# Attention rewritten: last tiles of two heads merged, and every product's banks laid out anew

**Profile.** The page is one execution under the profiler, slowest core; times in us unless marked ns, Lnnn a source line. Parts: engine busy times, 40 slices in busy tenths (PEclk is TensorE's granted clock), DMA queues, the critical chain, the costliest instruction groups (busy, mean ns, idle before and its releaser), DMA issues.

```text
span 1151.9 us, 18091 instructions
## 1 busy us (share of the span) xinstructions
PE 1022.0 (89%) x5815; PEld 799.3 (69%) x5816; DVE 469.6 (41%) x1271; ACT 329.7 (29%) x862; POOL 340.8 (30%) x514
## 2 busy tenths in 40 slices
PE   3898988889830499999999999799999999999998
PEld 2556665556520388888788887598888888888887
DVE  3665656566443345445444454452212112121111
ACT  1655655566502413222231000451111111111110
POOL 2635453544206646554664000442001000000000
PEclk9999989999955699999999999799999999999999
DMA  5234534353707745454553133501002001100100
GB/s 135 70 84 106 122 69 115 76 127 82 283 13 262 237 138 171 154 165 130 167 172 112 38 125 117 187 1 55 1 1 73 1 1 43 31 1 0 38 1 36
DMA packets 112691, 107.65 MB, mean 93 GB/s; under 512 B 63134, under 2 KB 73670, under 8 KB 112622
## 3 DMA queue, kind: packets, MB, share of 16 engines
q1 hardware_dynamic: 91278, 63.39, 19.0%
q10 hardware_dynamic: 18432, 33.56, 9.7%
q0 software_dynamic: 2912, 9.81, 2.6%
HBM read 77.97 MB, written 23.52 MB: 88 GB/s over the span
## 4 chain that ended last, share of the span: by engine, by line
PE 64%; POOL 2%; DMA 1%; DVE 1%; issue 1%; ACT 0%; POOLq 0%
PE ps_hm L1373 18%; PE ps_ym L1389 13%; PE ps_h L1071 12%; PE ps_y L1086 12%; PE ps_z L1389 4%; PE ps_t L1107 2%; POOL xs_dram L783 2%; PE ps_z L1092 2%; PE ps_x L1055 1%; PE ps_ut L1359 1%; PE ps_u L1350 0%; DMA xs<-xs_dram 0%; DMA xs_dram<-x_rows,slot_tok 0%; DMA x<-ys_dram,slot_flat 0%; DVE x L1255 0%
## 5 line engine op out<-in xcount | busy, mean ns | idle before, releaser
L1273 DVE SCALAR_TENSOR_TENSOR hT_lo<-ps_hm,hT_hi 128x512 fp32r<-128x512 f32 (+1 forms) x80 | 51.1, 638 | 254.5 <-ACT hT_hi L1328 254.5
L230 POOL TENSOR_SCALAR bias<-cum_bc,cum_i 128x128 f32<-128x128 f32 (+4 forms) x160 | 91.8, 574 | 139.5 <-issue 128.6
L1328 ACT ACTIVATE hT_hi<-ps_hm 128x512 fp32r<-128x512 f32 (+1 forms) x80 | 44.4, 556 | 299.8 <-PE ps_hm L1373 299.7
L1373 PE MATMUL ps_hm<-uT_hi,wa_hi 128*128 128x512 f32 (+1 forms) x320 | 120.6, 377 | 1.4 <-DVE uT_lo L1247 1.4
L1373 PE MATMUL ps_hm<-uT_hi,wa_lo 128*128 128x512 f32 (+1 forms) x320 | 119.7, 374 | 0.0
L1373 PE MATMUL ps_hm<-uT_lo,wa_hi 128*128 128x512 f32 (+1 forms) x320 | 119.6, 374 | 0.0
L256 ACT ACTIVATE probs<-probs,negmax 128x128 f32<-128x128 f32 (+4 forms) x160 | 95.4, 598 | 30.4 <-DVE negmax L326 21.8
L1195 POOL DMA_INDIRECT x<-ys_dram,slot_flat x18 | 17.1, 949 | 293.7 <-DMA out_y<-x 184.8
L1071 PE MATMUL ps_h<-xwa_hi,xT_hi 128*128 x200 | 90.5, 453 | 4.4 <-issue 4.4
L326 DVE CUSTOM_DVE_ANT_0 probs<-bias,ps_s 128x128 f32<-128x128 f32 (+4 forms) x160 | 78.4, 524 | 31.1 <-PE ps_s L467 22.2
L884 POOL TENSOR_TENSOR xwa_lo<-xw_raw,xwa_hi 128x512 fp32r<-128x512 f32 x56 | 71.5, 1290 | 57.8 <-ACT xwa_hi L925 57.3
(11 more groups left out here) (192 smaller groups left out, 1924.5 us busy)
## 6 DMA issues: line engine op xcount, KB each, us to landing
xw_raw<-in_w ACTq DMA_DIRECT2D x128, 256.0 KB, 3.1
cum_bc<-cum_dram SPq DMA_DIRECT2D x32, 288.0 KB, 4.3
xs_dram<-zero SPq DMA_DIRECT2D x1, 6900.0 KB, 24.1
xs<-xs_dram SPq DMA_DIRECT2D x25, 276.0 KB, 3.7
ys_dram<-ys SPq DMA_DIRECT2D x25, 256.0 KB, 2.3
x_rows<-x_pair SPq DMA_DIRECT2D x16, 320.0 KB, 5.3
out_y<-x SPq DMA_DIRECT2D x18, 256.0 KB, 2.2
q_raw<-in_q SPq DMA_DIRECT2D x32, 128.0 KB, 4.2
```

What stands on the lines that cost most here:

```text
L230: nc.gpsimd.tensor_scalar(bias[h][0:r, DOFF[t]:DOFF[t] + w], cum_bc[n][0:r, h, 0:w], -1.0, cum_i[n][0:r, t, h:h + 1], ALU.mult, ALU.add).t ...
L1273: nc.vector.scalar_tensor_tensor(hT_lo[g % RING][:, 0:w], ps_h[g % 2][:, 0:w], 0.0, hT_hi[g % RING][:, 0:w], ALU.max, ALU.subtract).then_i ...
L1328: nc.scalar.activation(hT_hi[g % RING][:, 0:w], ps_h[g % 2][:, 0:w], ACT.Relu).then_inc(h_hi_done, 1)
L1373: ins = nc.tensor.matmul(ps_h[g % 2][:, 0:w], wp[:, c, P * m:P * (m + 1)], up[:, c, 0:w], start=(j == 0), stop=(j == len(products) - 1))
```

**Starting point.**

| | us |
|---|---|
| median of 3 runs | 1154.62 |
| the profiled execution: its time, its span | 1153.81, 1151.9 |
| TensorE busy from 20 to 320 us, granted clock | 261.81, 0.97 |
| from 100 to 200 us, busy: TensorE, VectorE, ScalarE, GpSimd | 87.98, 59.79, 57.72, 42.72 |
| from 200 to 300 us, busy: TensorE, VectorE, ScalarE, GpSimd | 89.16, 60.15, 60.66, 51.18 |
| TensorE busy from 320 to 370 us (routing), granted clock | 8.38, 0.50 |
| turning x's last 64 rows (`ps_m<-ident,x_pair 64*128`), 16 transposes, busy | 4.3 |
| turning of q and k, all forms, busy: 12.4 + 11.4 + 4.4 + 3.6 | 31.8 |
| logits' products, both forms, busy: 17.7 + 4.6 | 22.3 |

**Task.**

```python
# 4 batches, 8 heads, 576 positions, head size 64
scores = q @ k.T / 8
cum = cumsum(maximum(s, 0))
scores = where(causal, -1e9, scores + minimum(-(cum[:, None] - cum[None, :]), 0))
attn = exp(scores - max(scores)); attn /= sum(attn) + 1e-9
x = heads side by side of attn @ v                 # (4, 576, 512)
logits, gate = x @ w_gate, sigmoid(x @ w_local)    # 8 experts; a token keeps the last expert when gate >= 0.5
x = p[e] * (relu(x @ w1[e]) @ w2[e])               # one expert for each token
u = x + (x.T @ U @ V).T
out = u + relu(u @ w_ch1) @ w_ch2
```

**Patch.** Attention is written anew, as straight code without parity. What it does:

- The last tile (64 rows) of both heads stands in one tile of 128 partitions, head 0 in the lower half and head 1 in the upper: one exponential, one read with bias, five transposes of 128 rows instead of ten of 64. The bias's diagonal of that tile is a mask that is added.
- Scores lie in two slots of two banks each, so 576 columns fit and the last 64 are no separate use of `ps_m`. q and k of the next pair are turned in slot 1, both at once, at step 3. The last tile uses slot 0, as the tile before it does.
- Values (`ps_v`) and turned rows (`ps_r`) have a bank each; `ps_r` also takes the last rows of q and k, and the logits.
- The logits come from `oT`, the values ahead of scaling, which is kept for a whole pair in two buffers, with the gates' weights split by head (zero for the other head's rows). VectorE multiplies by the reciprocal sums, and a reduction adds a batch's parts. The turning of x and its eviction are gone.
- The lags are 2, 4, 5 and 6 tiles instead of 2 and 3.
- Loads: q and k of pair 0 come ahead of the running sums; the sums of pair 0 come first after these; q, k and sums of pair i + 2 are issued ahead of v and of the store. U goes to `x_rows` by DMA rather than by GpSimd copies. VectorE's clearing of buffers stands behind the cumulative sum.

```diff
+T_LAG, V_LAG, O_LAG, L_LAG = 2, 4, 5, 6
+TILES = PAIRS * NT
+SLOT_OF = [1, 0, 1, 0, 0]
+QK_SLOT = 1
...
+    ps_s = [banks(f"ps_s{n}", 2) for n in range(2)]
+    ps_p = banks("ps_p", 2)
+    ps_v, ps_r = banks("ps_v", 1), banks("ps_r", 1)
...
+            load_qk(0)
...
+            load_cum(0)
+            load_qk(1)
+            load_v(0)
+            load_cum(1)
+            load_v(1)
+            for i in range(PAIRS):
+                if i + 2 < PAIRS:
+                    load_qk(i + 2)
+                    load_cum(i + 2)
+                if i == 0:
+                    for b in range(BATCH):
+                        sp.dma_start(x_rows[:, b, 0:END, UCOL:UCOL + RANK], U[0:FULL, :].rearrange("(t p) r -> p t r", p=P)).then_inc(u_in, 16)
+                        sp.dma_start(x_rows[0:LAST, b, END, UCOL:UCOL + RANK], U[FULL:SEQ, :]).then_inc(u_in, 16)
+                if 1 <= i and i + 1 < PAIRS:
+                    load_v(i + 1)
...
+                diag = out[rows, at:KEYS[t]]
+                if t < END:
+                    nc.gpsimd.affine_select(out=diag, in_=diag, pattern=[[-1, P]], compare_op=ALU.is_ge, fill=masked,
+                                            base=0, channel_multiplier=1).then_inc(bias_done, 1)
+                else:
+                    nc.gpsimd.tensor_tensor(diag, diag, end_mask[rows, :], ALU.add).then_inc(bias_done, 1)
...
+            for g in range(TILES + V_LAG):
+                if g >= V_LAG:
+                    evict_values(*divmod(g - V_LAG, NT))
+                if T_LAG <= g < TILES + T_LAG:
+                    evict_probs(*divmod(g - T_LAG, NT))
+                if g < TILES:
+                    exp(*divmod(g, NT))
...
+            def scores_with_bias(i, t):
+                for h in rows_of(t):
+                    k = 2 * (NT * i + t) + (2 if t == END else h + 1)
+                    dve.wait_ge(scores_done, k)
+                    dve.wait_ge(bias_done, k)
+                    if i:
+                        dve.wait_ge(p_ps, nth(i - 1, t, h))
+                    out, b = (probs_end, bias_end) if t == END else (probs[h][t], bias[h][t])
+                    nc.vector.tensor_tensor_reduce(
+                        out=out[:, :], in0=b[:, :], in1=ps_s[SLOT_OF[t]][:, BANK * h:BANK * h + KEYS[t]], scale=1.0, scalar=BIG,
+                        op0=ALU.add, op1=ALU.min, accum_out=negmax[:, i % 2, t, h:h + 1]).then_inc(biased, 1)
+
+            def evict_qk(i):
+                n = i % 2
+                dve.wait_ge(qk_ps, 2 * i + 1)
+                nc.vector.tensor_scalar(qT[n][:, 0:FULL], ps_s[QK_SLOT][:, 0:BANK], -HD ** -0.5, None, ALU.mult).then_inc(qk_out, 1)
+                dve.wait_ge(qk_end_ps, i + 1)
+                nc.vector.tensor_scalar(qT[n][:, FULL:SEQ], ps_r[:, 0:LAST], -HD ** -0.5, None, ALU.mult)
+                nc.vector.tensor_copy(kT[n][:, FULL:SEQ], ps_r[:, LAST:2 * LAST]).then_inc(qk_end_out, 1)
+                dve.wait_ge(qk_ps, 2 * i + 2)
+                nc.vector.tensor_copy(kT[n][:, 0:FULL], ps_s[QK_SLOT][:, BANK:2 * BANK]).then_inc(qk_out, 1)
...
+                nc.vector.tensor_tensor(x_pair[n][0:r, t, :].rearrange("p (h d) -> p h d", h=2),
+                                        ps_r[0:r, 0:P].rearrange("p (h d) -> p h d", h=2),
+                                        rsum[0:r, n, t, :].unsqueeze(2).to_broadcast([r, 2, HD]), ALU.mult).then_inc(normed, 1)
...
+                for j, (r, a, b) in enumerate(((P, 0, END), (LAST, END, NT))):
+                    ins = nc.vector.tensor_tensor(
+                        parts[0:r, a:b, :, 2 * c:2 * c + 2].rearrange("p t g h -> p t h g"),
+                        ps_r[0:r, 2 * GATES * a:2 * GATES * b].rearrange("p (t h g) -> p t h g", h=2, g=GATES),
+                        rsum[0:r, i % 2, a:b, :].unsqueeze(3).to_broadcast([r, b - a, 2, GATES]), ALU.mult)
+                    ins.then_inc(l_out, 1)
...
+            def turn_qk(i):
+                n = i % 2
+                pe.wait_ge(qk_in[n], 96 * (i // 2 + 1))
+                if i:
+                    pe.wait_ge(biased, nth(i - 1, 2, 1))
+                for m, src in enumerate((q_raw[n], k_raw[n])):
+                    for t in range(END):
+                        ins = nc.tensor.transpose(ps_s[QK_SLOT][:, BANK * m + P * t:BANK * m + P * (t + 1)], src[:, t, :], ident)
+                    ins.then_inc(qk_ps, 1)
+                if i >= 2:
+                    pe.wait_ge(normed, NT * (i - 2) + 3)
+                for m, src in enumerate((q_raw[n], k_raw[n])):
+                    ins = nc.tensor.transpose(ps_r[:, LAST * m:LAST * (m + 1)], src[0:LAST, END, :], ident[0:LAST, 0:LAST])
+                ins.then_inc(qk_end_ps, 1)
+
+            def scores(i, t):
+                n, ps = i % 2, ps_s[SLOT_OF[t]]
+                if t == 0:
+                    pe.wait_ge(qk_out, 2 * (i + 1))
+                elif t == 1 and i:
+                    pe.wait_ge(biased, nth(i - 1, END, 0))
+                elif t >= 2:
+                    pe.wait_ge(biased, nth(i, t - 2 if t < END else 3, 1))
+                head = [slice(HD * h, HD * (h + 1)) for h in range(2)]
+                if t < END:
+                    for h in range(2):
+                        nc.tensor.matmul(ps[:, BANK * h:BANK * h + KEYS[t]], qT[n][head[h], P * t:P * (t + 1)], kT[n][head[h], 0:KEYS[t]],
+                                         start=True, stop=True).then_inc(scores_done, 1)
+                else:
+                    pe.wait_ge(qk_end_out, i + 1)
+                    for h in range(2):
+                        nc.tensor.matmul(ps[head[h], 0:BANK], qT[n][head[h], FULL:SEQ], kT[n][head[h], 0:BANK], start=True, stop=True)
+                    for h in range(2):
+                        nc.tensor.matmul(ps[head[h], BANK:SEQ], qT[n][head[h], FULL:SEQ], kT[n][head[h], BANK:SEQ],
+                                         start=True, stop=True).then_inc(scores_done, 1)
+
...
+            def turn_probs(i, t):
+                for h in rows_of(t):
+                    pe.wait_ge(exp_done, nth(i, t, h))
+                    if t == END:
+                        pe.wait_ge(p_out, nth(i, END - 1, 1))
+                    elif t:
+                        pe.wait_ge(p_out, nth(i, t - 1, h))
+                    elif i:
+                        pe.wait_ge(p_out, nth(i - 1, END, 0))
...
+                        ins = nc.tensor.transpose(ps_p[0:kr, BANK * h + P * j:BANK * h + P * (j + 1)], src[:, P * j:P * j + kr], ident)
+                    ins.then_inc(p_ps, 1)
...
+                pe.wait_ge(v_out, g + 1)
+                if t == 1 and i:
+                    pe.wait_ge(l_out, 2 * i)
+                elif t == 3 and i + 2 < PAIRS:
+                    pe.wait_ge(qk_end_out, i + 3)
+                elif g:
+                    pe.wait_ge(normed, g)
+                nc.tensor.transpose(ps_r[0:ROWS[t], 0:P], oT[i % 2][:, P * t:P * t + ROWS[t]], ident).then_inc(o_ps, 1)
...
+                pe.wait_ge(v_out, NT * (i + 1))
+                pe.wait_ge(normed, min(NT * (i + 1) + 1, TILES))
+                pe.wait_ge(wg_done, 2)
                 for t in range(NT):
+                    ins = nc.tensor.matmul(ps_r[0:ROWS[t], 2 * GATES * t:2 * GATES * (t + 1)], oT[i % 2][:, P * t:P * t + ROWS[t]],
+                                           wg_split[:, i % PPB, :, :], start=True, stop=True)
...
+            for g in range(TILES + L_LAG):
+                i, t = divmod(g, NT)
+                if g < TILES:
+                    scores(i, t)
+                    if t == 3 and i + 1 < PAIRS:
+                        turn_qk(i + 1)
+                if V_LAG <= g < TILES + V_LAG:
+                    weighted_values(*divmod(g - V_LAG, NT))
+                if O_LAG <= g < TILES + O_LAG:
+                    output_rows(*divmod(g - O_LAG, NT))
+                if T_LAG <= g < TILES + T_LAG:
+                    turn_probs(*divmod(g - T_LAG, NT))
+                if t == 0 and i >= 2:
+                    part_logits(i - 2)
```

More of the change, by code:

```diff
@@ L127, in attention @@
[L127 to L140, removed]
@@ new lines, in attention @@
+    ps_p = banks("ps_p", 2)
+    ps_v, ps_r = banks("ps_v", 1), banks("ps_r", 1)
+    s_in, cum_out, wg_in, u_in = sem("s_in"), sem("cum_out"), sem("wg_in"), sem("u_in")
+    qk_in, v_in, cb_in, x_out = ([sem(f"{x}{n}") for n in range(2)] for x in ("qk_in", "v_in", "cb_in", "x_out"))
+    zeroed, relued, cum_done, cumT_ps, cumT_done = (sem(x) for x in ("zeroed", "relued", "cum_done", "cumT_ps", "cumT_done"))
+    wg_zeroed, wg_done, mask_done = sem("wg_zeroed"), sem("wg_done"), sem("mask_done")
@@ new lines, in attention @@
+    mask_link = sem("mask_link")
+    qk_ps, qk_out, qk_end_ps, qk_end_out = sem("qk_ps"), sem("qk_out"), sem("qk_end_ps"), sem("qk_end_out")
+    scores_done, bias_raw, bias_done, biased, exp_done = (sem(x) for x in ("scores_done", "bias_raw", "bias_done", "biased", "exp_done"))
```

(190 more changed lines are left out.)

383 lines of the change are left out of this document (123 added, 260 removed).

**Forecast.** TensorE was taken to bound attention. Work removed (27 us) and waits removed (20 + 5 + 7) made 59 us; less 8 us of new waits, about 51 off 1154.6 gave 1103 us, range 1088 to 1120.

**After the run.** Change in run time: -5.7%.

The changed kernel takes 1090.55 us (median of 4 runs, 1088.99 to 1092.07) against 1156.69 us before: a ratio of 0.9433 with a 95% interval of 0.9384 to 0.9481, 66 us less. The forecast was 1103 us in a range of 1088 to 1120. The profiled span is 1087.8 us against 1151.9, 64.1 less.

The account below looks back on a forecast made before the run.

Parts of the forecast that it names:

- TensorE's queue bounds the stage: Attention, ending at about 320 us: TensorE is busy 261.8 of 300 us, so shortening its queue should shorten the stage.
- The turning of x goes, 15 us of work and 5 of waiting: TensorE in attention: x transposes go, 10.5 and 4.3 us of work, plus the 5.2 us wait behind xT's eviction.
- The merged last tile saves 6.4 us and the last 64 columns 6: TensorE: 160 transposes become 80 of full size, 19.1 to 12.7 us; last score columns go from 10.4 to about 4.
- About 20 us of waits for q and k go: TensorE in attention: it stands 22.7 us for q and k; loads issued over a pair earlier should remove about 20.
- The start gives 7 us, as the sums land earlier for GpSimd: Kernel start: sums loaded ahead of the second pair's rows and v; some 7 of GpSimd's 10.8 us should go.
- New waits cost 0.1 us in each of 80 steps, 8 us: Attention's tile steps: new waits for VectorE's reading, scaling and the bank shared with logits, charged 8 us in all.
- the 0.9 us for each that was feared (1168 us): Rival: one-bank handovers cost 0.9 us in each of 80 steps, 72 us, ending at 1168; slower overall had chance 0.03.

**Why the prediction was right, and where its sizes were off.**

The kernel became 66 us faster (1156.7 to 1090.6, ratio 0.943), where 51 were forecast. The main cause is that TensorE, which sets attention's length, got less to do and almost nothing to wait for: its busy time to the end of attention fell from 265.1 to 235.3 us and its idle time from 54.6 to 18.2, and attention ended 66.2 us earlier.

The mechanism was right and its size too small by 15 us. As an estimate, three parts make up 16 of them: 6.8 us of the clock, which the forecast left out; 4.0 us of the old waits for ScalarE, which it left out too; and 5.5 us of new waits that it charged and that didn't come. Step by step:

- "TensorE's queue bounds the stage": right. It was busy 88% of the steady part and is now busy 98% of it. Taking waits from it (q and k loaded early in the old kernel, attention ends 20.3 us earlier) and then work (x not turned, 18.1 more) moved the end, and 6.2 us put back at the very start came out as 6.4 at the end.
- "The turning of x goes, 15 us of work and 5 of waiting": right. With it left out of the old kernel, whose q and k came early, attention ended 18.1 us sooner.
- "The merged last tile saves 6.4 us and the last 64 columns 6": about right, 5.1 and 5.9 by the rows (19.1 to 14.0, and 10.4 to 4.5), not tested by a run of their own.
- "About 20 us of waits for q and k go": right in size, 20.5 went in the old kernel when the q and k loads alone were moved ahead. The reason given, the earlier issue, is only one way to it. With the q and k loads put back behind v and the store in the changed kernel, TensorE waited for them once, 1.4 us at 35.7, and a pair took 14.78 us against 14.77. Turning q and k at the fourth step of the pair is enough in the steady rounds; that run took 1097.5 us, with attention ending 2.6 us later. What was missed is the clock. At waits of 1.3 to 3.0 us the granted clock stood at 1.2 GHz for some 3 to 7 us, and without them the same instructions of TensorE took 6.8 us less. The Trainium skill, "TensorE: Matmul & The Clock Gate", Part 1, says that the clock follows how busy the array has lately been; the trace agrees, with a granted clock of 0.96 from 26 to 250 us before and 1.00 after.
- "The start gives 7 us, as the sums land earlier for GpSimd": right in size, 6.4 with the start of the old kernel put back. The wait that was to shrink, GpSimd's 10.8 us for the sums, still shows 10.4, as GpSimd now begins to wait earlier. What moved is its end, from 20.95 to 14.95 us, and TensorE's first scores, from 20.5 to 13.1, for which q and k also come ahead of the sums. Which of the two loads gives the 6.4 us wasn't separated.
- "New waits cost 0.1 us in each of 80 steps, 8 us": this term was too large. Few came: 2.5 us, 14 waits of 0.2, in 224 us. Other products of the same step run while a one-bank handover is done, so the 0.9 us for each that was feared (1168 us) is far off. The forecast looked at the new waits and not at the old small ones, those for ScalarE's copies of the turned probabilities: 4.0 us in the old kernel, 11.5 with q and k early, 13.3 with x not turned either, none in the changed kernel. With the values three tiles late instead of four in the changed kernel, it took 1104.1 us, 13.5 more, and 4.8 us of these waits were there. So the new layout took most of them and the fourth tile the rest. The waits for the bank of the turned rows grew from 2.5 to 9.6 us in that run, and this was the larger part of its loss.
- Routing gave 3.7 us back, as its first product stands 7.5 us behind attention's last instead of 3.75. The last store of rows is now issued close to the end, where the old kernel still turned x (with x not turned in the old kernel the distance was 5.9 us); that the end of the block waits for it is argued from the order of the code, not shown.

In a table, by the end of attention in the traces:

| kernel | ends at, us | step |
|---|---|---|
| before | 319.74 | |
| q and k loaded early | 299.45 | -20.3 |
| and x not turned | 281.34 | -18.1 |
| the whole change | 253.49 | -27.9 |

Of the last step, the start is 6.4 (measured by undoing it) and the last tile with its 64 columns 11.9 (from rows: 5.1, and 10.4 + 0.9 of waits down to 4.5). About 9.6 is left for the later values and the separate banks; the kernel without x's turning still had 13.3 us of waits for ScalarE. The changed kernel with the values a tile earlier had 4.8 of them. What the banks alone give, with all else as before, no run shows.

**What to carry to other kernels.**

Where one engine is near 90% busy, add its waits up as carefully as its work: here they were the larger half, and waiting cost TensorE a second time through its clock (6.8 us). When one wait is removed, look for what stood hidden behind it; moving the loads alone gained 20 us, not 28, as the next wait grew from 4.0 to 11.5. Whoever makes a stage later must look at what stands in the same load queue behind that stage's buffer: with v released a tile later and the running sums queued behind its load, the whole gain was lost (1180 us).

**What the runs showed that was not expected.**

- TensorE's clock fell to 1.2 GHz behind waits as short as 1.26 us, and stayed there for under 4 us (0.50 from 56 to 58 us, 1.00 again from 60). But another wait of 1.25 us, ahead of the product at 128.9, left it at 1.00, and so did one of 1.42 us at 35.7 us in the changed kernel with late q and k. What tells them apart stays open. About half of TensorE's busy time in the changed kernel's attention is transposes, and with no waits the clock stays at 1.00 through them.
- The order in one load queue was worth over 80 us: with v's load ahead of the sums', and q and k behind the store, the kernel took 1180.2 us, with only q and k moved back 1097.5.
- Putting the values one tile earlier cost 13.5 us, and the larger part (7.1 us of waits) came from which product happens to stand between the writing of a shared bank and its next use, one of 0.44 us instead of one of 0.95 us.
